# Attention scores in two row halves of TensorE, and a reordered expert stage

## The edit

Blocks 8, 1 and 0 keep the block diagonal. Blocks 2 to 7 are scored two at a time for one head: 64 rows of q times 128 queries on one half of the array's rows, with the other head on the other half and in another bank. The first of the two blocks then also sees 64 keys that it may not see, so a small bf16 matmul adds -8e9 to them. There are nine tiles still, in four groups, and one buffer of probabilities for both pairs. In the expert stage the first tile's ReLUs move from VectorE to ScalarE, and both parts of the next tile's x go ahead of a weight split or between two of them. The second down-product of the first tile is split around the transposes of the next x.

```diff
-KEYS = [BLOCK * (b + 1) for b in range(NBLK)]
-CHUNKS = [(b + 2) // 2 for b in range(NBLK)]
-POFF = [P * sum(CHUNKS[:b]) for b in range(NBLK)]
+BOTH = (8, 1, 0)
+NBOTH = len(BOTH)
+QSLOT = [sorted(BOTH).index(b) for b in BOTH]
+TILES = [(None, b) for b in BOTH] + [(h, i) for i in (3, 2, 1) for h in range(2)]
+KEYS = [BLOCK * (i + 1) if h is None else P * (i + 1) for h, i in TILES]
+CHUNKS = [(n + P - 1) // P for n in KEYS]
+POFF = [P * sum(CHUNKS[:k]) for k in range(len(TILES))]
 PCOLS = P * sum(CHUNKS)
-KC = CHUNKS[-1]
-
-GROUPS = [(8, 6), (7, 5, 1), (4, 2, 3, 0)]
-TILE_ORDER = [b for g in GROUPS for b in g]
-GROUP_END = [2, 5, 9]
+PADDED = [k for k in range(len(TILES)) if KEYS[k] % P]
+KC = CHUNKS[0]
+
+GROUPS = [(0, 1, 2), (3, 4), (5, 6), (7, 8)]
+GROUP_END = [3, 5, 7, 9]
 NG = len(GROUPS)
 
-S_COL = {8: 0, 6: 576, 7: 0, 5: 512, 1: 896, 4: 0, 2: 320, 3: 512, 0: 768}
-
-S_LAST = (6, 7, 1, 2, 0)
-S_READY = {8: 1, 6: 1, 7: 2, 5: 3, 1: 3, 4: 4, 2: 4, 3: 5, 0: 5}
-BANK_END = {8: 2, 6: 2, 7: 3, 5: 5, 1: 5, 4: 7, 2: 7, 3: 9, 0: 9}
-NS = len(S_LAST)
+S_COL = [0, 576, 704, 0, 512, 0, 512, 0, 512]
+
+S_READY = [1, 1, 1, 2, 3, 4, 5, 6, 7]
+BANK_END = [3, 3, 3, 4, 5, 6, 7, 8, 9]
+NS = S_READY[-1]
+
+SUM_GROUPS = [(0, 3), (3, 5), (5, 9)]
+NSUM = len(SUM_GROUPS)
+
+MASKED = -8.0e9
 
...
-UNITS = [((8, 1, 0, 4),), ((6, 1, 0, 4),), ((7, 1, 0, 4),), ((5, 1, 0, 3), (8, 1, 4, 1)), ((4, 1, 0, 3),), ((2, 2, 0, 2),), ((0, 2, 0, 1),)]
-UNIT_NORMED = [1, 2, 3, 4, 6, 8, 9]
+UNITS = [((0, 0, 4),), ((0, 4, 1), (1, 0, 1), (2, 0, 1)), ((3, 0, 4),), ((4, 0, 4),), ((5, 0, 3),), ((6, 0, 3),), ((7, 0, 2), (8, 0, 2))]
+UNIT_NORMED = [1, 3, 4, 5, 6, 7, 9]
 NU = len(UNITS)
 NU_DVE, NU_ACT = 4, 3
 
-PSTEP = 7
-PBLOCKS = PSTEP * 4 + NBLK
+PSTEP = 7 * BLOCK
+PT_COLS = 4 * PSTEP + SEQ
 
 O_SPLIT = 6
...
         kd = [sb(f"kd{t}", [P, SEQ], F32, a) for t in range(2)]
-        qbd = [sb(f"qbd{t}", [P, NBLK, P], F32, a) for t in range(2)]
+        qbd = [sb(f"qbd{t}", [P, NBOTH, P], F32, a) for t in range(2)]
+        qd = [sb(f"qd{t}", [P, SEQ - NBOTH * BLOCK], F32, a) for t in range(2)]
+        mask_rows = sb("mask_rows", [P, P], BF16, a)
+        mask_vals = sb("mask_vals", [P, BLOCK], BF16, a)
         wst = sb("wst", [P, WCOLS], F32, a)
         still = sb("still", [P, P], BF16, a)
         vd = [sb(f"vd{t}", [P, 2, KC, HD], F32, a) for t in range(2)]
-        prob = sb("prob", [P, PCOLS + 2 * P], F32, a)
-        PT = sb("PT", [P, PBLOCKS, 2, HD], F32, a)
+        prob = sb("prob", [P, PCOLS], F32, a)
+        PT = sb("PT", [P, 2, PT_COLS], F32, a)
         nmax = [sb(f"nmax{t}", [P, NBLK], F32, a) for t in range(2)]
         sums = [sb(f"sums{t}", [P, NBLK], F32, a) for t in range(2)]
...
                     half = slice(HD * h, HD * h + HD)
-                    sp.dma_start(qbd[t][half, :, half], qT[ds(n, 1), half, :].rearrange("o d (b q) -> (o d) b q", b=NBLK)).then_inc(q_in[t], 16)
+                    sp.dma_start(qbd[t][half, :, half], qT[ds(n, 1), half, 0:NBOTH * BLOCK].rearrange("o d (b q) -> (o d) b q", b=NBOTH)).then_inc(q_in[t], 16)
+                sp.dma_start(qd[t][:], qT[ds(n, 1), :, NBOTH * BLOCK:SEQ].rearrange("o d s -> (o d) s")).then_inc(q_in[t], 16)
 
             def load_k(n, t):
                 sp.dma_start(kraw[t][:], kT[ds(n, 1)].rearrange("o d s -> (o d) s")).then_inc(k_in[t], 16)
...
@@ -778,6 +789,8 @@
                 if last:
                     x_hi_part(0, range(2, 4))
                 exps(n + 1, 1 - t, 2)
+                act.wait_ge(t_done, NU * n + NU)
+                exps(n + 1, 1 - t, 3)
                 evacuate_x(n)
 
             act.wait_ge(warm_zero, 2)
...
@@ -886,8 +899,13 @@
             turn_rows(NT - TT + 2, 2)
             for tt in range(1, TT):
                 gate_sum(NT - TT + tt, tt)
+            for hf in range(2):
+                act.wait_ge(g1_done, hf + 1)
+                act.activation(hid[:, hf, :], psS[:, hf, :], ACT.Relu).then_inc(relu_early, 1)
             hidden_hi(0, 0)
             hidden_hi(0, 1)
+            x_hi(1, psT[:, 0, :])
+            keep_x(1)
 
             act.wait_ge(slots_ready, 1)
             act.wait_ge(sets_ready, 1)
...
             new = act.value_load(tab_new[0:1, 1:2], min_val=0, max_val=1)
             def next_tile(i, new, sets, turned_x):
 
+                first = isinstance(i, int) and i == 0
                 with act.If(new):
-                    for u in range(2):
-                        act.wait_ge(g1_done, 2 * i + u + 1)
-                        unit_hi(u, sets)
-                    x_hi(i + 1, turned_x)
-                    keep_x(i + 1)
+                    act.wait_ge(g1_done, 2 * i + 1)
+                    unit_hi(0, sets)
+                    if not first:
+                        x_hi(i + 1, turned_x)
+                        keep_x(i + 1)
+                    act.wait_ge(g1_done, 2 * i + 2)
+                    unit_hi(1, sets)
                     for u in range(2, 4):
                         act.wait_ge(g2_done, 2 * i + u - 1)
                         unit_hi(u, sets)
                 with act.Else():
-                    x_hi(i + 1, turned_x)
-                    keep_x(i + 1)
+                    if not first:
+                        x_hi(i + 1, turned_x)
+                        keep_x(i + 1)
                     no_new_set(i)
 
             next_tile(0, new, 2, psT[:, 0, :])
...
-                cols = slice(([0] + GROUP_END)[g], GROUP_END[g])
+                k0, k1 = SUM_GROUPS[g]
+                dve.wait_ge(exp_done, NBLK * n + k1)
+                cols = slice(k0, k1)
                 dve.tensor_scalar(sums_eps[t][:, cols], sums[t][:, cols], EPS, None, ALU.add).then_inc(eps_done, 1)
-                dve.wait_ge(eps_done, NG * n + g + 1)
+                dve.wait_ge(eps_done, NSUM * n + g + 1)
                 dve.reciprocal(rinv[t][:, cols], sums_eps[t][:, cols]).then_inc(rinv_done, 1)
 
-            def maximum(n, t, g, b):
-                k = TILE_ORDER.index(b)
-                dve.wait_ge(s_done, NS * n + S_READY[b])
-                dve.tensor_reduce(nmax[t][:, k:k + 1], s_tile(t, g, b), AX.X, ALU.max, negate=True).then_inc(max_done, 1)
+            def maxima(n, t, g):
+                for k in GROUPS[g]:
+                    dve.wait_ge(s_done, NS * n + S_READY[k])
+                    dve.tensor_reduce(nmax[t][:, k:k + 1], s_tile(g, k), AX.X, ALU.max, negate=True).then_inc(max_done, 1)
 
             def probs_even(n, t, u):
 
...
@@ -953,20 +976,16 @@
 
             def pair(n, t, last=False):
                 probs_even(n, t, 0)
-                for b in GROUPS[0]:
-                    maximum(n + 1, 1 - t, 0, b)
+                maxima(n + 1, 1 - t, 0)
                 probs_even(n, t, 2)
                 if last:
                     split_x(0, range(0, 2))
-                for b in GROUPS[1]:
-                    maximum(n + 1, 1 - t, 1, b)
+                maxima(n + 1, 1 - t, 1)
                 reciprocals(n + 1, 1 - t, 0)
                 probs_even(n, t, 4)
-                for b in GROUPS[2][0:2]:
-                    maximum(n + 1, 1 - t, 2, b)
+                maxima(n + 1, 1 - t, 2)
                 probs_even(n, t, 6)
-                for b in GROUPS[2][2:4]:
-                    maximum(n + 1, 1 - t, 2, b)
+                maxima(n + 1, 1 - t, 3)
                 reciprocals(n + 1, 1 - t, 1)
                 reciprocals(n + 1, 1 - t, 2)
                 split_weights(n + 1)
...
@@ -1219,9 +1243,7 @@
                 logits_in(T0 + tt, tt)
                 choose(T0 + tt, tt)
                 file(T0 + tt, tt, NB - 1)
-            relu(0, 0)
             slot_tables()
-            relu(0, 1)
             hidden_lo(0, 0)
...
@@ -1233,10 +1255,10 @@
             dve.wait_ge(sets_ready, 1)
             n = dve.value_load(tab_n[0:1, 0:1], min_val=2, max_val=NTILE_MAX)
             next_half = dve.value_load(tab_raw[0:1, 1:2], min_val=0, max_val=2)
-            for u in range(2):
-                tile_unit_lo(1, next_half, u)
+            x_lo(1, psT[:, 0, :])
+            tile_unit_lo(1, next_half, 0)
             combine(0, rows_early[:, 1:2])
-            x_lo(1, psT[:, 0, :])
+            tile_unit_lo(1, next_half, 1)
 
             with dve.Fori(1, n) as i:
                 half = dve.value_load(tab_raw[0:1, ds(i, 1)], min_val=0, max_val=2)
...
@@ -1246,12 +1268,11 @@
                 next_half = dve.value_load(tab_raw[0:1, ds(i + 1, 1)], min_val=0, max_val=2)
                 hidden_lo(i, 0)
                 hidden_lo(i, 1)
+                x_lo(i + 1, psT[:, 0, :])
                 with dve.If(next_half):
                     unit_lo(i + 1, 0, next_half)
-                    x_lo(i + 1, psT[:, 0, :])
                     unit_lo(i + 1, 1, next_half)
                 with dve.Else():
-                    x_lo(i + 1, psT[:, 0, :])
                     dve.sem_inc(ex_lo, 2)
 
                 dve.wait_ge(rows_in, 16 * i)
...
@@ -1261,27 +1282,41 @@
 
         @block.tensor
         def _(pe):
```

(167 more changed lines are left out.)

## What the kernel has to compute

```python
scores = scale * q @ k.T                      # 576 x 576 for each of 32 heads
scores = where(block_i >= block_j, scores, -1e9)   # blocks of 64
attn = softmax(scores)
x = (attn @ v) as 2304 tokens x 512
h = max(x @ w1, x @ w2, x @ w3)               # 512 -> 768
x = h @ w_out                                 # 768 -> 512
# routed layer
do_compute = (x @ w_skip) > 0
e = argmax(x @ w_gate), gate = softmax(x @ w_gate)[e]
out = x; out[do_compute] += gate * (relu(x @ w1[e]) @ w2[e])   # 512 -> 1024 -> 512
```

## Where the time went without the edit

| | before |
|---|---|
| median of 3 runs | 607.05 us (606.92 to 607.07) |
| profiled execution, its own time | 609.5 us |
| span of its profile | 607.6 us |
| TensorE busy | 583.1 us (96%) |
| VectorE busy | 395.9 us (65%) |
| ScalarE busy | 241.3 us (40%) |
| GpSimd busy | 250.3 us (41%) |

### Profiler output for the unedited kernel

One profiled execution on the slowest core, in us unless ns is written; L12 is line 12 of the kernel. 1 busy time (PEld: TensorE's weight loads), 2 busy tenths in 40 slices (PEclk: granted clock), 3 DMA queues, 4 the chain that ended last, 5 costly groups with the idle time before them and its releaser, 6 DMA issues.

```text
span 607.6 us, 11609 instructions
## 1 busy us (share of the span) xinstructions
PE 583.1 (96%) x3394; PEld 492.0 (81%) x3394; DVE 395.9 (65%) x1107; ACT 241.3 (40%) x594; POOL 250.3 (41%) x295
## 2 busy tenths in 40 slices
PE   7999999999999999999999999999999996989994
PEld 5677677777768998998999999899899874767772
DVE  4676676766762111785488388488559878588882
ACT  3676675665762112122112112111211451566661
POOL 2856667567653110131132023023122331177775
PEclk8999999999999999999999999999999999999998
DMA  6353443534511302001000100200102610999710
GB/s 162 70 145 88 135 118 97 144 96 116 136 46 46 122 1 105 1 1 70 36 1 33 73 0 0 104 0 0 69 35 84 247 70 5 378 417 374 301 33 18
DMA packets 42458, 60.37 MB, mean 99 GB/s; under 512 B 25709, under 2 KB 29933, under 8 KB 39232
## 3 DMA queue, kind: packets, MB, share of 16 engines
q1 hardware_dynamic: 40576, 57.60, 28.5%
q0 software_dynamic: 1856, 2.44, 1.3%
HBM read 50.36 MB, written 11.45 MB: 102 GB/s over the span
## 4 chain that ended last, share of the span: by engine, by line
PE 87%; DMA 4%; DVE 4%; issue 2%; SPq 1%; ACT 1%; DVEq 0%; POOL 0%; POOLq 0%; ACTq 0%
PE psS L1416 37%; PE psS L1270 12%; PE psT L1461 8%; PE psO L1300 8%; PE psT L1322 8%; PE psT L1482 5%; PE psS L1461 4%; PE psS L1482 4%; DMA rows<-token_list 2%; DMA raw<-x_rows,rows_get 1%; DMA qbd<-qT 1%; PE psS L1477 1%; DVE nmax L934 1%; DVE PT L940 0%; DVE xgL L1128 0%
## 5 line engine op out<-in xcount | busy, mean ns | idle before, releaser
L1416 PE MATMUL psS<-xsH,WH 128*128 128x384 f32 x432 | 145.8, 337 | 1.2 <-ACT m L810 1.2
L1416 PE MATMUL psS<-xsH,WL 128*128 128x384 f32 x432 | 144.5, 335 | 0.0
L1416 PE MATMUL psS<-xsL,WH 128*128 128x384 f32 x432 | 144.5, 335 | 0.0
L629 POOL TENSOR_TENSOR hL<-hmax,hH 128x384 fp32r<-128x384 f32 x36 | 43.8, 1217 | 208.0 <-ACT hH L814 198.3
L1002 DVE SCALAR_TENSOR_TENSOR dot_junk<-xo,w9b 128x512 bf16<-128x512 f32 x135 | 105.0, 833 | 0.0
L1270 PE MATMUL psS<-kd,qbd 128*128 128x512 f32 (+7 forms) x320 | 92.6, 422 | 2.5 <-DMA qbd<-qT 1.8
L562 POOL TENSOR_SCALAR prob<-prob,rinv 128x576 f32<-128x576 f32 (+2 forms) x144 | 78.7, 564 | 32.2 <-DVE rinv L929 32.1
L934 DVE TENSOR_REDUCE nmax<-psS 128x1 f32<-128x576 f32 (+2 forms) x144 | 64.4, 485 | 33.0 <-PE psS L1270 29.9
L1416 PEld LDWEIGHTS psS<-xsH,WH 128*128 128x128 f32 x432 | 81.1, 188 | 1.6 <-ACT m L810 1.4
L1416 PEld LDWEIGHTS psS<-xsL,WH 128*128 128x128 f32 x432 | 81.1, 188 | 0.2
L1416 PEld LDWEIGHTS psS<-xsH,WL 128*128 128x128 f32 x432 | 81.1, 188 | 0.0
(11 more groups left out here) (180 smaller groups left out, 835.2 us busy)
## 6 DMA issues: line engine op xcount, KB each, us to landing
raw<-wexp SPq DMA_DIRECT2D x24, 1024.0 KB, 9.2
wst<-wpack SPq DMA_DIRECT2D x16, 384.0 KB, 4.6
kraw<-kT SPq DMA_DIRECT2D x16, 288.0 KB, 3.5
qbd<-qT SPq DMA_DIRECT2D x32, 144.0 KB, 4.0
out<-xo SPq DMA_DIRECT2D x18, 256.0 KB, 2.1
x_rows<-xo SPq DMA_DIRECT2D x18, 256.0 KB, 2.3
vd<-v_main SPq DMA_DIRECT2D x16, 256.0 KB, 3.1
w9b<-w SPq DMA_DIRECT2D x1, 2304.0 KB, 9.8
```

The source lines that it names most:

```text
L1416: last = pe.matmul(psS[:, m, 0:TB], w_up(wb, m, kc, j), xb[:, kc, :], start=(kc == 0 and r == 0), stop=(kc == DC - 1 and r == 2))
```

## A guess before measuring

TensorE was taken to set the attention stage's pace: a pair falls from 10.97 to near 10.3 us, gaining 10 us; the expert stage gives about 2 us, set-up costs under 1 us. Forecast 596 us, range 583 to 604 us.

## On the chip

Faster: a run takes 0.91% less time than it did.

The changed kernel takes 602.41 us (median of 5 runs, 600.20 to 603.85) against 607.07 us before (5 runs, 606.92 to 607.75). The ratio is 0.9909, with a 95% interval of 0.9886 to 0.9933: faster by 4.7 us, not by the 11 us that were forecast. The profiled execution took 603.85 us, with a span of 601.8 us.

A forecast was written before the change was run, and what follows sets the result against it.

The forecast's parts named there:

- the price of the new score work: Attention stage, TensorE: 1920 columns at 1.8 ns, 3.45 us, with masks 3.65 us; about 1.6 us less in a pair.
- The waits: Attention stage, TensorE: waits of 0.4 us at the third score group and 0.5 us before the last transposes.
- The rival: Copy ahead of reciprocals: TensorE's work or another wait sets the period, above 10.75 us; time within 1.5 us of 602.4.
- The expert stage: Reordering gives back about 2 us of TensorE's waits for VectorE: 2.6 us for x's low part, 2.0 us for ReLUs.
- The strongest way to slower: Attention stage: row halves don't overlap, 3072 columns run in turn, 0.35 us more a pair plus masks; 613 us; slower 0.06.

## Review

### Why the prediction was wrong

**The direction and the mechanism were right, the size was not.** 596 us was forecast and 602.4 us measured; the gain is 4.7 us where 11 us were expected. Nearly all of the difference lies in the attention stage, where a pair of heads was to take 10.3 us instead of 10.97 us and takes 10.85 us.

**The main cause.** The change is faster because two heads' scores run side by side in the two row halves of TensorE: with the second head made to wait for the first the kernel takes 635.7 us, with 5.60 us for the three groups of heads in a pair instead of 2.61 us. It is faster by so little because the new score work saves 1.2 us in a pair and not 1.6 us, the transposes beside it take 0.35 us more, and 0.7 us come back as waits: 0.12 us of a pair are left. The sums of one pair, read from the starts of TensorE's instructions, are these:

| us in a pair | before | after | difference | forecast |
|---|---|---|---|---|
| score matmuls and masks | 5.27 | 4.08 | -1.2 | -1.6 |
| 25 transposes | 2.84 | 3.18 | +0.35 | 0 |
| weighted sums | 2.87 | 2.87 | 0 | 0 |
| waits | under 0.1 | 0.72 | +0.7 | +0.9 |
| period | 10.97 | 10.85 | -0.12 | -0.7 |

**The step that failed is the price of the new score work, and of the work next to it.** The forecast took 1920 columns at 1.8 ns and 0.2 us for the masks, 3.65 us. The masks take 0.12 us for each of three groups, 0.37 us in all. The four matmuls of blocks 8, 1 and 0, two of them of 64 columns and one of 128, take 1.47 us for 768 columns, 1.9 ns a column. The heads take 2.61 us with their masks, so 2.24 us without them, where 1152 columns at 1.8 ns are 2.07 us. Together that is 0.43 us. The transposes were put at no change without a reason: eight of them ahead of a group of heads take 0.97 us, against 0.87 us ahead of a score group that uses all rows; six take 0.80 us, and four 0.59 us. With equally many transposes before and after, these take 0.35 us more in a pair. The excess sits next to the halves: the last transpose ahead of the heads holds TensorE for 0.20 us (105.26 to 105.46 us) and the first behind the masks for 0.16 us (106.55 to 106.72 us), the others for 0.11 us. That the passage between all rows and halves causes it is argued from this place; no run took it apart.

**The waits were seen, and sized well.** 0.9 us were forecast and 0.72 us came: about 0.24 us at the third score group, which waits for the exponentials of the first, and 0.48 us before the last transposes, which wait for VectorE's copy of an earlier unit. The forecast put the second on VectorE's copies between maxima. The copy did come late in VectorE's order, behind maxima and behind two small instructions for the reciprocals, which the forecast didn't name. That the second wait is a matter of order is shown: with this one copy put ahead of the two small instructions the kernel takes 597.8 us, 4.6 us less, the period falls to 10.38 us, and the wait is gone from the trace. The rival, that the period of the change was set by TensorE's own work or by another wait right behind, falls with it. The remaining parts agree: 10.14 us of work and the 0.24 us of waits that are left.

The Trainium skill, in "TensorEngine Tiling (Array Packing)", section "PSUM Bottleneck", says that tiling makes TensorE faster but not the emptying of PSUM, which may become the bottleneck. The trace agrees in part: TensorE waits, for VectorE's copy among others, but VectorE is busy for only 24.6 of 32 us, and the order of its instructions was enough to lose 4.6 us.

**The expert stage was right.** About 2 us were forecast. With the expert stage of before put back the kernel takes 604.2 us, 1.8 us more (the times alone don't set this apart from noise), and TensorE's four waits for the low part of x, 2.5 us in all, are there again. The traces of before and after differ by 2.4 us in this stage. In the changed kernel a later tile takes 13.4 us instead of 14.0 us (first products at 566.29 and 579.68 us; before, at 570.89 and 584.88 us). Of the 2.1 us that the first tile wins, 2.0 us are lost in the next two tiles: the waits for their gathered rows went from 1.3 to 2.6 us, and TensorE also waits there for weight splits and ReLUs.

**The strongest way to slower did not come.** Row halves that run one after another would have given 613 us by the forecast, and give 635.7 us when forced to. The forecast was too low for the groups of heads here too: made to wait, the three take 5.60 us where 2304 columns at 1.8 ns and 0.2 us for the masks are 4.35 us. Some 0.4 us of the 5.60 us are the semaphore that forces them.

**What stays open** is part of the spread. The five runs of the change took 600.20 and 600.27 us with a mean granted clock of 0.997, 602.41 us with 0.994, and 603.35 and 603.85 us with 0.990 and 0.991. In the profiled one TensorE ran at the lower of its two levels, 1.2 GHz, from 10.5 to 17.3 us, after waits of 0.61 us for the queries and 1.66 us for exponentials; in the profiled run of before it did so for 3.4 us. Filling these waits with matmuls on zeros kept the start at 2.4 GHz, but in that run the clock fell at 533 us instead, and the median stayed at 601.9 us. In the profiled run the weighted sums start at 23.75 us, 2.2 us later than in the two traces of kernels with the same attention stage and no such stretch (21.56 us with the expert stage of before, 21.49 us with the masks in another order). How much of the 4.7 us the clock takes away isn't settled. The loop over pairs isn't touched by it: with the expert stage of before and no slower stretch 14 pairs take 151.80 us, in the change 151.84 us.

### What to carry to other kernels

When one engine has no gap and its work is cut, price the new waits by walking one period of the loop through all engines, in the order in which their instructions stand; here one copy behind two tiny instructions was worth 4.6 us, as much as the whole change. Price small matmuls and changes between shapes by rows of their own, not by columns: masks, narrow score matmuls and the dearer work at the passages between array shapes took about 0.8 us of the 1.6 us that a count of columns promised in a pair.

### What was not expected of the hardware

In this trace a matmul on one row half doesn't wait for an earlier one on the other half. With the program order score, mask, score, mask, one pair for each head, both heads' scores still started together (two of 0.69 us within 0.70 us, from 103.31 us), the masks came at 104.27 us, and the kernel took 602.2 us against 602.4 us with both scores first. A semaphore put them in turn, at 635.7 us. The Trainium skill, in "TensorE: Matmul & The Clock Gate", section "Part 3: Packing small matmuls — row/col tiling", calls matmuls strictly first in, first out. The measurement differs for these two halves, if the records' order is the order on the array, and the measurement decides.
